# Queries, keys and values laid out for the attention stage ahead of the kernel

## The diff under test

The inputs are laid out ahead of the launch. Queries come turned, two heads on the 128 partitions, with the zeros of the block diagonal (512 KB for a tile in place of 256 KB). Keys come as overlapping stretches of 96 columns with room for the 24 maxima (737 KB for a batch and head pair). Values come as padded rows of 2 KB. The three gate weights come as one array. The transposes, their copies, the edge copies and most of the zeroing are gone from the kernel; the query buffers become four. The key maxima of the first batch are now taken from the windows, behind the first block means.

```diff
-def build(nc, q, k, v, moe_w_skip, moe_w_gate, moe_w1, moe_w2, moe2_w_gate, moe2_w1, moe2_w2, out):
+def build(nc, q_turned, k_windows, v_rows, v, gates_packed, moe_w1, moe_w2, moe2_w1, moe2_w2, out):
...
-        qbd = [part(HP, 2, P) for _ in range(2)]
-        q_nat = [part(DM) for _ in range(3)]
+        qbd = [part(HP, 2, P) for _ in range(QR)]
...
-                sp.dma_start(k_nat[b % 2][:, j, :].rearrange("p (h d) -> p h d", h=H), src
-                             ).then_inc(s.k_tile[b % 2 * TB + j], 16)
+                sp.dma_start(kwin[b % 2][:, h, :, :].rearrange("p n w -> p (n w)"), k_windows[b, :, h, :]
+                             ).then_inc(s.k_in[b % 2 * HP + h], 16)
...
-                sp.dma_start(q_nat[t % 3].rearrange("p (h d) -> p h d", h=H), q_rows[b, w * P:(w + 1) * P]
-                             ).then_inc(q_in[t % 3], 16)
+                sp.dma_start(qbd[t % QR].rearrange("p h a m -> p (h a m)"), q_turned[t]).then_inc(q_in[t % QR], 16)
...
-                sp.dma_start(vwin[g % VR][p0:p0 + hi - lo, :].rearrange("p (h d) -> p h d", h=H), v_rows[b, lo:hi]
-                             ).then_inc(v_in[g % VR], 16)
+                sp.dma_start(vwin[g % VR][0:WK, :], v_rows[b, QH * n:QH * n + WK, :]).then_inc(v_in[g % VR], 16)
...
-            for j in range(0, TB, 2):
-                load_k(0, j)
+            load_k(0, 0)
+            load_k(0, 1)
             load_queries(0)
-            load_queries(1)
-            sp.wait_ge(s.zeroed, 1)
+            load_k(0, 2)
+            load_k(0, 3)
             load_window(0)
             load_window(1)
-            load_queries(2)
-            load_k(1, 0)
+            load_queries(1)
             load_window(2)
-            sp.wait_ge(s.q_turned, 1)
-            load_queries(3)
             keep_means(0)
             sp.wait_ge(s.v_sum_out, 64)
             for g in range(3):
                 load_means(g)
-            load_k(1, 1)
+            load_queries(2)
             for g in range(3, VR):
                 load_window(g)
                 load_means(g)
-                load_k(1, g - 1)
-            load_k(1, TB - 1)
...
+            load_queries(3)
+            sp.dma_start(gate_weights[:, :, :].rearrange("p c e -> p (c e)"), gates_packed).then_inc(s.gates_in, 16)
+            for h in range(HP):
+                load_k(1, h)
...
-                if t + 4 < NT:
-                    sp.wait_ge(s.q_turned, t + 2)
-                    load_queries(t + 4)
...
+                if t + QR < NT:
+                    sp.wait_ge(s.scored, 2 * t + 2)
+                    load_queries(t + QR)
+                if b >= 1 and b + 1 < B and w < 2:
+                    sp.wait_ge(s.scored, NH * b)
+                    load_k(b + 1, 2 * w)
+                    load_k(b + 1, 2 * w + 1)
...
-            left_edges(0)
-            right_edges(0)
-            maxima(0)
-            pool.wait_ge(s.blocks_in2, 16)
-            fold(0, 0, slice(1, 2))
+            for h in range(HP):
+                pool.wait_ge(s.kmax, h + 1)
+                nc.gpsimd.tensor_copy(kwin[0][:, h, :, WK:W],
+                                      kmaxT[0][:, h, :].rearrange("p (o n) -> p o n", o=1).to_broadcast([P, NH, NB])
+                                      ).then_inc(s.windows_made, 1)
...
-            for j in range(TB):
-                turn_k(j, bank[j])
-            turn_queries(0)
-            turn_queries(1)
             score(0)
             score(1)
...
-                if g % 2 == 0 and g // 2 + 2 < NT:
-                    turn_queries(g // 2 + 2)
...
-            for j in range(TB):
-                put_k(j, bank[j])
-            act.wait_ge(s.zeroed, 2)
-            put_queries(0)
-            put_queries(1)
...
-                if g % 2 == 0 and g // 2 + 2 < NT:
-                    put_queries(g // 2 + 2)
...
+            first_mean(0)
+            block_max(0, 0)
+            first_mean(1)
+            for h in range(1, HP):
+                block_max(0, h)
...
-                if kk is not None and kk % 2 == 0:
-                    put_k(kk, bank[7])
...
+def lay_out(q, k, v, moe_w_skip, moe_w_gate, moe2_w_gate, **rest):
...
+    q_turned = np.zeros((batch, tiles, 2, dim, heads // 2, 2, 2, half), q.dtype)
+    turned = q.reshape(batch, heads // 2, 2, tiles, 2, half, dim).transpose(0, 3, 2, 6, 1, 4, 5)
+    for x in range(2):
+        q_turned[:, :, x, :, :, :, x, :] = turned[:, :, x]
+    padded = np.pad(k, ((0, 0), (0, 0), (WINDOW, WINDOW), (0, 0)))
+    keys = np.stack([padded[:, :, n * half:n * half + half + 2 * WINDOW] for n in range(seq // half)], axis=2)
+    keys = np.pad(keys, ((0, 0), (0, 0), (0, 0), (0, seq // BLOCK), (0, 0)))
+    n, w = keys.shape[2:4]
+    k_windows = keys.reshape(batch, heads // 2, 2, n, w, dim).transpose(0, 2, 5, 1, 3, 4)
+    v_rows = np.pad(v.transpose(0, 2, 1, 3), ((0, 0), (WINDOW, WINDOW), (0, 0), (0, 0)))
...
```

More of the change, by code:

```diff
@@ L44, in __init__ @@
     def __init__(self, sem):
-        self.k_tile = [sem(f"k_tile{i}") for i in range(12)]
+        self.k_in = [sem(f"k_in{i}") for i in range(8)]
         self.first_chain = sem("first_chain")
-        self.k_turned = sem("k_turned")
-        self.kT_vector = sem("kT_vector")
-        self.kT_scalar = sem("kT_scalar")
         self.kmax = sem("kmax")
@@ L67, in __init__ @@
         self.q_in2 = sem("q_in2")
+        self.q_in3 = sem("q_in3")
         self.v_in0 = sem("v_in0")
@@ L181, in build @@
     PR = 3
+    QR = 4
     SCALE = float(D) ** -0.5
@@ L634, in _ @@
                                     pattern=[[-1, P]], channel_multiplier=1).then_inc(s.identity, 1)
-            for i in range(VR):
-                nc.gpsimd.memset(vwin[i], 0.0)
             nc.gpsimd.memset(idx_out[:, :], 0)
[L639 to L644, removed]
+            nc.gpsimd.memset(idx_in[:, :], 0)
             nc.gpsimd.memset(masks[:, :, 0:WK], 0.0)
             nc.gpsimd.memset(masks[:, :, WK:], LOG_BLOCK / SCALE).then_inc(s.zeroed, 1)
-            pool.wait_ge(s.zeroed, 2)
+            pool.wait_ge(s.zeroed, 1)
             for m in range(3):
@@ L912, in _ @@
             qx = bank[6]
-            kx = bank[7]
             lg = bank[7][:, 0:NL]
             lg_last = bank[1][:, 0:NL]
[L917 to L934, removed]
             def score(g):
@@ L1370, in load_quarter @@
                               ).then_inc((s.first_weights, s.second_weights)[e], 16)
-            for j in range(1, TB, 2):
-                act.dma_start(k_nat[0][:, j, :].rearrange("p (h d) -> p h d", h=H), k_rows[0, j * P:(j + 1) * P]
-                              ).then_inc(s.k_tile[j], 16)
             for group in range(2):
                 load_blocks(group)
-            for j in range(TB):
-                put_k(j, bank[j])
-            act.wait_ge(s.zeroed, 2)
-            put_queries(0)
-            put_queries(1)
             exps(0)
@@ L1384, in _ @@
             for g in range(HT + 2):
-                kk = prepared(g)
-                if kk is not None and kk % 2 == 1:
-                    put_k(kk, bank[7])
                 if g < PIECES // 2:
@@ L1971, in _ @@
             list_tokens(link, E - 1, (lambda: None, lambda: None))
-_INS = ["q", "k", "v", "moe_w_skip", "moe_w_gate", "moe_w1", "moe_w2", "moe2_w_gate", "moe2_w1", "moe2_w2"]
+_INS = ["q_turned", "k_windows", "v_rows", "v", "gates_packed", "moe_w1", "moe_w2", "moe2_w1", "moe2_w2"]
+def lay_out(q, k, v, moe_w_skip, moe_w_gate, moe2_w_gate, **rest):
+    import numpy as np
+    batch, heads, seq, dim = q.shape
+    half = 64
+    tiles = seq // (2 * half)
+    q_turned = np.zeros((batch, tiles, 2, dim, heads // 2, 2, 2, half), q.dtype)
[8 more added lines that the diff above has]
+    v_rows = np.pad(v.transpose(0, 2, 1, 3), ((0, 0), (WINDOW, WINDOW), (0, 0), (0, 0)))
+    gates = np.concatenate([moe2_w_gate, moe_w_skip[:, None], moe_w_gate], axis=1)
+    wide = gates.shape[1]
+    return dict(rest, v=v,
+                q_turned=q_turned.reshape(batch * tiles, 2 * dim, 2 * heads * half),
+                k_windows=k_windows.reshape(batch, 2 * dim, heads // 2, n * w),
+                v_rows=v_rows.reshape(batch, seq + 2 * WINDOW, heads * dim),
+                gates_packed=gates.reshape(-1, 2 * dim, wide).transpose(1, 0, 2).reshape(2 * dim, -1))
 def kernel(**inputs):
```

148 lines of the change are left out of this document (24 added, 124 removed).

## The computation

```python
def _attn_ref(q, k, v):                      # block 32, window 16
    k_sum = k.reshape(B, H, nb, block, D).max(axis=3)
    v_sum = v.reshape(B, H, nb, block, D).mean(axis=3)
    scores_l = scale * np.matmul(q, k.transpose(0, 1, 3, 2))
    mask_l = np.abs(pos[:, None] - pos[None, :]) < window
    scores_s = scale * np.einsum('bhsd,bhnd->bhsn', q, k_sum) + np.log(block)
    scores_all = np.concatenate([np.where(mask_l, scores_l, -1e9), scores_s], axis=-1)
    a = softmax(scores_all)
    return np.matmul(a, np.concatenate([v, v_sum], axis=2))

def _moe_ref(x, w_skip, w_gate, w1, w2):     # rows with x @ w_skip > 0 take their best expert
    y = gate * (np.maximum(x @ w1[e], 0) @ w2[e]); out = x + y
def _moe2_ref(x, w_gate, w1, w2):            # greedy, each expert takes exactly N / E rows
    out = np.maximum(x @ w1[e], 0) @ w2[e]
```

## Where the time went without the edit

| what | before |
|---|---|
| time, median of 3 runs | 765.97 us (765.37 to 767.14) |
| profiled execution's own time | 766.38 us |
| its span | 764.7 us |
| TensorE matmul busy, whole span | 689.3 us (90%) |
| VectorE, ScalarE, GpSimd busy | 363.2, 218.6, 207.4 us |
| last gate products of attention (L993) | at 182.09 us |
| bytes moved, mean rate | 120.41 MB, 157 GB/s |
| packets, and those under 512 B | 130279, 95660 |

### Profiler output for the unedited kernel

One profiled execution on the slowest core, in us unless ns is written; L12 is line 12 of the kernel. 1 busy time (PEld: TensorE's weight loads), 2 busy tenths in 40 slices (PEclk: granted clock), 3 DMA queues, 4 the chain that ended last, 5 costly groups with the idle time before them and its releaser, 6 DMA issues.

```text
span 764.7 us, 15993 instructions
## 1 busy us (share of the span) xinstructions
PE 689.3 (90%) x5442; PEld 483.9 (63%) x5442; DVE 363.2 (47%) x1531; ACT 218.6 (29%) x701; POOL 207.4 (27%) x288
## 2 busy tenths in 40 slices
PE   3789899897799999973499999999999999999995
PEld 3679788796599998962464555555555455454552
DVE  4577778878322222237757365473653636400000
ACT  3679788883111122210010211111111111111210
POOL 7376657732223322330102102021020210320001
PEclk8899999999899999985699999999999999999998
DMA  9999999688492539710427024070250712570000
GB/s 225 203 230 221 237 237 214 160 215 289 140 393 97 189 106 404 277 16 2 160 106 278 27 111 181 14 277 28 92 198 15 265 41 72 221 277 14 28 14 28
DMA packets 130279, 120.41 MB, mean 157 GB/s; under 512 B 95660, under 2 KB 95668, under 8 KB 130032
## 3 DMA queue, kind: packets, MB, share of 16 engines
q1 hardware_dynamic: 115312, 87.90, 38.0%
q10 hardware_dynamic: 9360, 15.47, 6.6%
q0 software_dynamic: 5552, 16.31, 6.1%
HBM read 105.52 MB, written 15.80 MB: 159 GB/s over the span
## 4 chain that ended last, share of the span: by engine, by line
PE 73%; DMA 8%; DVE 7%; POOL 4%; issue 4%; SPq 3%; POOLq 0%; ACTq 0%; ACT 0%; DVEq 0%
PE bank L1252 22%; PE bank L1267 22%; PE bank L1111 5%; PE bank L1096 5%; PE bank L946 3%; PE bank L1181 3%; PE bank L968 2%; PE bank L956 2%; DMA rows<-mix,idx_out 2%; DMA mix<-rows,idx_in 2%; POOL scratch L708 1%; DMA scratch<-in_q 1%; PE bank L1214 1%; DMA weights<-in_v 1%; PE bank L980 1%
## 5 line engine op out<-in xcount | busy, mean ns | idle before, releaser
L1267 PE MATMUL bank<-weights,scratch 128*128 128x512 f32 x384 | 175.2, 600 | 0.0
L1252 PE MATMUL bank<-scratch,weights 128*128 128x384 f32 x512 | 174.5, 494 | 0.2 <-issue 0.2
L1252 PEld LDWEIGHTS bank<-scratch,weights 128*128 128x128 f32 x512 | 93.4, 190 | 61.4 <-issue 7.6
L1267 PEld LDWEIGHTS bank<-weights,scratch 128*128 128x128 f32 x384 | 69.6, 190 | 70.7 <-issue 68.4
L1343 ACT ACTIVATE scratch<-shared,neg_max 128x120 f32<-128x120 f32 x192 | 73.5, 387 | 23.1 <-DVE neg_max L1505 19.3
L1456 ACT ACTIVATE scratch<-bank 128x384 f32<-128x384 f32 x64 | 31.4, 490 | 150.4 <-PE bank L1252 150.4
L708 POOL TENSOR_TENSOR scratch<-scratch,row_inv 128x480 f32<-128x480 f32 x48 | 47.3, 986 | 66.7 <-DVE row_inv L1515 66.3
L883 POOL DMA_INDIRECT out<-scratch,idx x24 | 24.8, 1033 | 148.3 <-ACT scratch L1462 146.5
L1462 ACT COPY scratch<-bank 128x512 f32<-128x512 f32 x24 | 14.1, 586 | 151.2 <-PE bank L1267 151.2
L946 PE MATMUL bank<-scratch 128*128 128x120 f32 x384 | 53.4, 286 | 0.0
L1505 DVE CUSTOM_DVE_ANT_0 shared<-bank,scratch 128x120 f32<-128x120 f32 x192 | 42.6, 278 | 21.7 <-PE bank L946 19.6
(11 more groups left out here) (259 smaller groups left out, 960.4 us busy)
## 6 DMA issues: line engine op xcount, KB each, us to landing
weights<-in_moe_w SPq DMA_DIRECT2D x20, 2048.0 KB, 7.9
scratch<-in_moe_w SPq DMA_DIRECT2D x8, 2048.0 KB, 12.5
weights<-in_moe_w ACTq DMA_DIRECT2D x16, 512.0 KB, 5.7
mix<-in_v SPq DMA_DIRECT2D x40, 192.0 KB
rows<-row SPq DMA_DIRECT2D x24, 272.0 KB, 4.5
scratch<-in_q SPq DMA_DIRECT2D x24, 256.0 KB, 5.1
weights<-in_k SPq DMA_DIRECT2D x21, 256.0 KB, 5.7
weights<-in_v ACTq DMA_DIRECT2D x24, 192.0 KB, 4.4
```

Of the source, the lines that this page charges most:

```text
L1252: last = mm(hb2[f % 2][:, 0:CAP], w1_sb[odd][:, c, f * P:(f + 1) * P], xT2[odd][:, c, :], start=(c == 0), stop=(c == C - 1), skip_group_ch ...
L1267: last = mm(yb2[c % 2][:, :], hT2[odd][:, f, c * P:(c + 1) * P], w2_sb[odd][:, f, :], start=(f == 0), stop=(f == FC - 1), skip_group_check ...
```

## Timing with the edit

Run time went up by 0.57%.

| | before | after |
|---|---|---|
| median of 20 runs, taken side by side | 766.88 us (764.23 to 772.28) | 771.83 us (766.74 to 776.75) |
| ratio of times, 95% interval | | 1.0057 [1.0034, 1.0079] |
| profiled execution's own time and span | 766.38, 764.7 us | 770.49, 768.7 us |
| TensorE matmul busy | 689.3 us | 674.2 us |
| ScalarE busy | 218.6 us | 183.6 us |

The kernel became 0.6% slower, where 18 us less had been forecast. The transposes and their copies are gone (ScalarE is busy 35 us less), yet in this pair of profiles attention ended where it had. TensorE's busy time fell by 15 us and not by the 32 us that the transposes had been busy; the mean granted clock over the span also fell, from 0.956 to 0.946.

The account below looks back on a forecast made before the run. TensorE was taken to bound attention, with VectorE next: 44 half tiles times 0.45 to 0.5 us give 20 to 22 us, less some 3 us at the start, about 18 us saved. Forecast 748 us, range 737 to 760 us.

Parts of the forecast that it names:

- TensorE sets the pace throughout: Attention: TensorE takes about 3.25 us for each of 48 half tiles; removing 28 us of transposes gives 20 to 22 us.
- the forecast's rule: Attention loop: about 28 us of transposes taken off TensorE were counted as 20 to 22 us of time.
- VectorE is the next bound: Attention: VectorE keeps about 2.5 us for a half tile, with waits 2.75 to 2.8 us, once the transposes are gone.
- The transfers do not take the lead: Attention's transfer queue: about 12 MB more, but larger packets; 41 MB at 372 GB/s take about 110 us instead of 134.
- The start (3 us later): Start of attention: a batch's 2.9 MB of key windows, their maxima and block means precede the first scores, costing some 3 us.
- The strongest way to the other side: Attention's transfers: 41 MB at the old 218 GB/s take 188 us, attention ends some 35 us later, about 800 us; slower 0.08.

## Review

### Why the prediction was wrong

The main cause: the change paid for transposes that were mostly hidden with bytes that were not. With most transfers of queries and keys left out of the changed kernel (14.0 MB less), its ratio to the kernel before falls from 1.0057 to 0.9887, 13 us; its attention ended 5.8 and 9.8 us earlier than in two profiles of the changed kernel (the stale data may also shift the routing of rows a little, so the 13 us are the rougher figure). That kernel moved about the bytes of the kernel before (27.8 MB in this queue against 29.1), in larger packets. So all the work taken off the engines was worth about 9 us (0.0113 of 767) where 18 had been forecast, and the transfers took 13: together the 4.4 us that were lost. With the zeros of the block diagonal alone left out the ratio falls to 0.9997 [0.9969, 1.0025], 4.6 us of the 13.

**The step that failed: TensorE sets the pace throughout, at about 3.25 us for each half tile, so that 28 us of transposes are worth 20 to 22 us of time.** It read 94% busy over 40 us as a bound. The mean hides two kinds of stretches. In the steady ones TensorE has no gap, and there taking out the query transposes did shorten a tile, from 5.57 us to 5.19. (That is 2.6 us for a half tile, where 2.4 had been counted as TensorE's work.) In the others VectorE's block maxima (two of 0.94 us with a half tile), GpSimd's block sums or a transfer end last, and the two half tiles with the maxima take 7.4 us in both kernels. Taking three quarters of the query transposes out of the kernel before, with no byte added, gave 765.07 us, ratio 0.9972 [0.9941, 1.0003]: 2 us for 11 us of matmuls, where the forecast's rule would have given 8. With all query transposes gone, larger packets and no bytes added, it was 763.63 us, ratio 0.9966.

**VectorE is the next bound, at 2.75 to 2.8 us for a half tile: too low.** With the transfers left out, batches 1 and 2 took 34.9 and 36.7 us, 2.9 to 3.1 us for a half tile. With the block sums left out too, they took 33.0 and 34.8, so that only batch 1 came to 2.75, and attention ended at 166.7 us, 13 us earlier than before. That was the most that any run gave. Cutting the block sums of the changed kernel into single additions did nothing (ratio 1.0061): it is their work beside the scaling, or the wait for their data, not their lumps; which of the two was not separated.

**The transfers do not take the lead, since about 12 MB more come at the rate of large packets: the bytes were right, the rate was not.** 41.85 MB had been put at 372 GB/s and 110 us. They moved at 316 GB/s and took 133 us, nearly the share of before (69.8% of 190 us against 70.3%). The 372 came from a stage with the queue in use 27% of the time, and was carried to one where two queues fill the engines. The same shows in transfers whose size had not changed: a store of rows landed 6.0 us after its issue, 4.5 before, and pieces of v 6.9 us, 4.4 before. A tile's queries, now twice as many bytes, took 9.4 us, 5.1 before. ScalarE waited 12.3 us for stores between 60 and 150 us, 1.1 before. DMA: Bandwidth & Descriptors of the Trainium skill, section Specifications, asks for at least 512 bytes for line rate. The trace agrees in sign (the same 29 MB in 61.4% of 190 us instead of 70.3% when keys and values came in 2 KB packets and queries kept 256 bytes), but packets that large did not pay for 12 MB more.

**Not foreseen: what stands ahead in the queue.** The 2.9 MB of keys for the second batch are issued together at 28 us, and the queries of tile 4 behind them hold the scores until 49 us. The head start of 5.3 us that the changed kernel had at the fourth half tile (34.2 against 39.5 us) was gone at the eighth (55.5 against 54.7). Spreading those keys over three tiles was worse, 779.19 us, since then their maxima waited 8.5 us in each batch.

**Not foreseen: the clock.** TensorE, busy 1.8 of the 4 us from 34 to 38 us while transfers landed, was granted 1.2 GHz for the next 10 us. 48 added matmuls in those gaps kept it at 2.4 GHz, and the kernel took 769.28 us, ratio 1.0013 [0.9984, 1.0043] against 1.0057 [1.0034, 1.0079]: about 3 us, likely but not certain by the intervals, and its profile does not place the gain, since attention ended at 182.0 us, between the 179.5 and 183.5 of the changed kernel. TensorE: Matmul & The Clock Gate of the Trainium skill, section HAM oscillation, describes such a case: waits for transfers between bursts of matmuls leave each next burst at the lower clock. The windows here agree (0.58 granted from 38 to 50 us, 1.00 with the added matmuls). Taking work from an engine that waits anyway can thus make its remaining work slower: with three quarters of the query transposes out of the kernel before and the transfers as they were, 0.68 was granted from 43 to 53 us, where it had been 1.00.

**The start (3 us later) was right**: the first turned probabilities were copied at 27.5 us in place of 25.0.

**The strongest way to the other side, that the added bytes move at the old 218 GB/s and attention ends 35 us later,** had the right cause, transfers, and the wrong size: the rate rose to 316 GB/s, and 5 us were lost, not 35. (Its own terms, 188 and 43 us of transfers, add up to 231 us, which is 48 us behind the old end of attention, not 35.)

**Open.** In the first profiles attention ends at the same time, and the kernel still ends 4 us later. The loss lies between the first and the second load of expert weights of the second mixture: 36.9 us in both profiles of the kernel before, 41.2 and 39.4 in those of the changed one, with a lower granted clock. No instruction there was changed. Among the other variants it took 36.9 to 41 us. Why it came out longer in the changed kernel twice is not settled. In the second pair of profiles attention did end 5 us later. How the lost 5 us divide between attention and this stretch is therefore open.

### What to carry to other kernels

An engine that is 94% busy on average need not be the bound: look at the time of each step of the loop, find the steps in which it has no gap, and count the gain for those alone. Before host-side layout trades on-chip work for bytes, read the share of the transfer engines in that stretch, and take the rate of a stretch that is as full. Near 1.0 added bytes cost, though not their whole transfer time: 14.0 MB were worth 13 us here and 6.3 MB of zeros 4.6 us, under 1 us for each MB, where a MB at 316 GB/s takes 3.2 us. Nor does a full share by itself hold a kernel up: the values in larger packets took the queue in the kernel before from 70.3% to 59.9%, and gained at most 3 us. Lay out what adds no bytes (compact queries in a contiguous buffer, rows of 2 KB): that version took 763.63 us, 0.3% below the kernel before and 0.9% below the changed one.

### What the runs showed of the hardware

- The layout of a stationary operand costs: with float32 columns 32 bytes apart a weight load took 333 ns, contiguous 198 to 201 ns, and the matmuls behind it 409 ns in place of 288. SBUF — State Buffer of the Trainium skill, section Door 1: The DMA port swizzle, puts the stride that costs nothing at four float32 at most, by lines of 16 bytes; at eight, the trace shows the cost; no run tried four.
- From 25 to 140 us the transfer engines were full at 218 GB/s with mostly 256-byte packets and at 304 GB/s with mostly larger ones, two queues in use each time. With the values alone in larger packets 220 GB/s took a share of 0.85 in place of 0.98.
- 48 matmuls of no use, added where the engine waited, held its clock at 2.4 GHz from 32 to 60 us; the fourth half tile came at 39.0 us in place of 34.2, but the kernel was no slower (769.28 us against 771.83).
